# Sparse attention followed by two MLPs: q and k transposed and v interleaved by the host, a second set of score banks, the value product four steps behind

### Which function is being tuned?

```python
# q, k, v: (2, 8, 768, 64) f32, n_global = 8, n_local = 96
scores = q @ k.T / 8
keep   = (key < n_global) | (0 <= query - key < n_local)
bias   = -2.0 ** -(h + 1) * where(global and not local, n_local, |query - key|)   # head h
a      = softmax(where(keep, scores + bias, -1e9))
x      = heads_side_by_side(a @ v)                       # 1536 x 512
h      = x @ w_in                                        # 1536 x 1024
x      = layernorm(h * softmax(h)) * g_ln @ w_out        # 1536 x 512
h      = x @ w1                                          # 1536 x 2048
out    = (max(h, 0) + alpha * min(h, 0)) @ w2            # 1536 x 512
```

### What was edited?

The host hands q and k over as [pair, 128, 768], with the head dimension of two heads on the partitions, and v with the two heads of a pair side by side, so the loads write the operands directly. The transposes of q and k and their four copies per step disappear; a small ScalarE copy per pair (`glob_keys`) repeats the global keys. Scores of odd steps go to a second bank, so scores wait for the maxima of the step before the last one. The scale moves into the maximum instruction. The value product runs four steps behind, and its copy moves from ScalarE to VectorE. The distance tables and the first biases are made ahead of the branch. Sums are inverted in the same step instead of the next one. Weight loads are issued earlier, GpSimd's splits have new places, the down product goes by blocks of `w_out` as they arrive, and the second MLP's `w2` is split while the last down product runs.

```diff
-            def qk_transposes(s):
-                ...
             def scores(m):
-                pe.wait_ge(qT_ready, m + 1)
-                pe.wait_ge(kT_ready, m + 1)
+                if u == 0:
+                    pe.wait_ge(first_in[m], 32)
+                elif i0 == 0:
+                    pe.wait_ge(qk_in[par], 32 * ((u + 1) // 2))
+                if i0 == 0:
+                    pe.wait_ge(glob_ready, u + 1)
                 ...
-                wait(pe, max_done, 2 * m)
+                wait(pe, max_done, 4 * (m if m == STEPS - 1 else m - 1))
...
-            qk_transposes(0)
-            qk_transposes(1)
             for m in range(STEPS):
                 scores(m)
-                if m >= 3:
-                    values(m - 3)
-                if m >= 2:
-                    transposes(m - 2)
-                ...
-                if m >= 1 and m + PER_PAIR < STEPS:
-                    qk_transposes(m + PER_PAIR)
+                if m >= LAG_V:            # 4
+                    values(m - LAG_V)
+                if m >= LAG_T:            # 2
+                    transposes(m - LAG_T)
...
 # ScalarE
             for m in range(STEPS):
-                if 2 <= m and m + 2 < STEPS:
-                    evac_q(m + 2)
                 exps(2 * m)
                 exps(2 * m + 1)
-                if m >= 3:
-                    evac_x(m - 3)
-                if m >= 2:
-                    evac_p0(m - 2)
+                if m % PER_PAIR == PER_PAIR - 1 and m + 1 < STEPS:
+                    glob_keys((m + 1) // PER_PAIR)
+                if m >= LAG_T:
+                    evac_p0(m - LAG_T)
...
 # VectorE
             limits()
-            distances()
+            tables()
+            bias_of(0)
             dve.wait_ge(route_ready, 1)
             with dve.If(...):
                 ...
-            tables()
-            evac_k(0)
-            evac_k(1)
-            bias_of(0)
...
             for m in range(STEPS):
-                if 2 <= m and m + 2 < STEPS:
-                    evac_k(m + 2)
-                if m >= 1:
-                    inverses(m - 1)
                 maxes(2 * m)
                 maxes(2 * m + 1)
-                ...
-                if m >= 2:
-                    evac_p1(m - 2)
+                if m >= LAG_V:
+                    evac_x(m - LAG_V)
+                inverses(m)
+                if m >= LAG_T:
+                    evac_p1(m - LAG_T)
+                if m in (1, 4, 7):
+                    bias_of(m // 3 + 1)
...
 # GpSimd
-            for g in range(GROUPS):
+            for g in range(GROUPS - 1):
                 pool.wait_ge(x2_evac, 2 * (g + 1))
                 for m in range(2):
                     split_x(g, m)
+            for f in range(K1):
+                if f < K1 - 1:
+                    pool.wait_ge(wo_free, f + 1)
+                else:
+                    pool.wait_ge(x2_done, 2 * GROUPS)
+                split_w2(f)
+            pool.wait_ge(x2_evac, 2 * GROUPS)
+            for m in range(2):
+                split_x(GROUPS - 1, m)
...
 # TensorE, end of the first MLP
             hidden(0)
+            ln_transposes(GROUPS - 1, 1)
             hidden(1)
-            ln_transposes(GROUPS - 1, 1)
             down(GROUPS - 1)
```

More of the change, by code:

```diff
@@ L13, in attention_then_two_mlps @@
     P = 128
-    B, H, S, D = q.shape
-    DM = H * D
+    PAIRS, _, S = q.shape
+    D = P // 2
+    DM = w_in.shape[0]
+    H = DM // D
+    B = 2 * PAIRS // H
     F1 = w_in.shape[1]
     F2 = w1.shape[1]
-    PAIRS = B * H // 2
     TILES = S // P
@@ L35, in attention_then_two_mlps @@
     PER_PAIR = TILES // 2
+    LAG_T, LAG_V = 2, 4
     ROWS = WIN // 2
@@ L154, in attention_then_two_mlps @@
         rel_i = at("rel_i", XH + 16384, [P, 2, TW], i32)
-        rel = at("rel", XH + 16384 + 2688, [P, 2, TW])
+        far = at("far", XH + 16384 + 2688, [P, TW])
         pr = at("pr", XH + 16384, [P, PR, 2, WIN])
@@ L162, in attention_then_two_mlps @@
         g_key_i = at("g_key_i", WK + 20480, [P, S], i32)
-        g_q, g_k, g_v, g_qT, g_kT, g_pT, g_p, g_key, g_glob, g_rel = (
+        g_q, g_v, g_qT, g_kT, g_pT, g_p, g_key, g_glob, g_rel = (
             at(f"g_{name}", M1 + 32768 + 4 * S * n, [P, S])
-            for n, name in enumerate(("q", "k", "v", "qT", "kT", "pT", "p", "key", "glob", "rel")))
+            for n, name in enumerate(("q", "v", "qT", "kT", "pT", "p", "key", "glob", "rel")))
         g_loc, g_dist, g_keep, g_fill = (
@@ L181, in attention_then_two_mlps, with sps @@
         banks = [ctx.enter_context(nc.psum_tensor(f"bank{n}", [P, 2, 512], f32)) for n in range(4)]
-        sps = [[banks[0][:, j, WIN * e:WIN * (e + 1)] for j in range(2)] for e in range(2)]
         ptps = [banks[1][:, h, :].rearrange("p (e j n) -> p e j n", e=2, j=2) for h in range(2)]
         ops = [banks[2][:, n, 0:2 * P].rearrange("p (e n) -> p e n", e=2) for n in range(2)]
-        qps, kps = (banks[3][:, w, 0:2 * P] for w in range(2))
+        def sps(m, e, j):
+            bank = banks[3 if m % 2 and m < STEPS - 1 else 0]
+            return bank[:, j, WIN * e:WIN * (e + 1)]
         hps = [banks[n][:, :, :].rearrange("p a n -> p (a n)") for n in (3, 0)]
@@ L194, in attention_then_two_mlps @@
         g_ops = banks[2][:, 0, 0:P]
-        g_tps = [banks[3][:, n, 0:S // 2] for n in range(2)]
         gps = [banks[n][:, w, :] for n in (3, 0) for w in range(2)]
@@ L214, in attention_then_two_mlps @@
         tab_step, bias_made = sem("tab_step"), sem("bias_made")
-        qkt_done, qT_ready, kT_ready = sem("qkt_done"), sem("qT_ready"), sem("kT_ready")
+        glob_ready = sem("glob_ready")
         s_done, max_done, exp_done = sem("s_done"), sem("max_done"), sem("exp_done")
@@ L225, in attention_then_two_mlps @@
         tr_done, lnh_ready, lnl_ready = sem("tr_done"), sem("lnh_ready"), sem("lnl_ready")
-        x2_done, x2_evac = sem("x2_done"), sem("x2_evac")
+        x2_done, x2_evac, wo_free = sem("x2_done"), sem("x2_evac"), sem("wo_free")
         g_done, gneg_done, gw_done, gh_ready, gl_ready = (sem("g_done"), sem("gneg_done"), sem("gw_done"),
@@ L236, in wait, with regions @@
                 eng.wait_ge(s, value)
+        def regions(u):
+            return kT[:, u % 2, REG:].rearrange("p (r c) -> p r c", c=REG)
         block = ctx.enter_context(nc.Block())
@@ L243, in load_qk @@
                 par = u % 2
[L245 to L248, removed]
+                wait(sp, s_done, PER_PAIR * (u - 1))
+                sp.dma_start(qT[:, par, :], q[u, :, :]).then_inc(qk_in[par], 16)
+                sp.dma_start(regions(u)[:, :, GLOB:REG], k[u, :, :].rearrange("p (t n) -> p t n", n=P))\
+                  .then_inc(qk_in[par], 16)
             def load_v(u):
@@ L253, in load_v @@
                 wait(sp, pv_done, PER_PAIR * (u - 1))
[L254 to L263, removed]
+                vu = v[u, :, :, :, :]
+                glob = vu[0:GLOB // 2, 0:1, :, :].to_broadcast([GLOB // 2, TILES, 2, P])
+                for dst, before, cur in zip(vw, BEFORE, (HALF, P)):
+                    r = before // 2
+                    sp.dma_start(dst[0:r, par, 1:TILES, :, :], vu[HALF - r:HALF, 0:TILES - 1, :, :])\
+                      .then_inc(v_in[par], 16)
+                    sp.dma_start(dst[r:r + GLOB // 2, par, :, :, :], glob).then_inc(v_in[par], 16)
+                    sp.dma_start(dst[r + GLOB // 2:ROWS, par, :, :, :], vu[0:cur // 2, :, :, :])\
+                      .then_inc(v_in[par], 16)
             def load_weights(raw, w, arrived, n):
@@ L272, in _ @@
             for m in range(PER_PAIR):
[L273 to L276, removed]
+                toks = slice(2 * P * m, 2 * P * (m + 1))
+                sp.dma_start(qT[:, 0, toks], q[0, :, toks]).then_inc(first_in[m], 16)
             sp.wait_ge(zeros_ready, 1)
             load_v(0)
+            load_qk(1)
             sp.dma_start(gcol[:, :], g_ln).then_inc(vec_in, 16)
             sp.dma_start(acol[:, :], alpha).then_inc(vec_in, 16)
+            load_weights(wi_raw, w_in, wi_in, 0)
             for u in range(PAIRS - 1):
@@ L283, in _ @@
                     load_qk(u + 2)
+                if u + 1 < PARTS:
+                    load_weights(wi_raw, w_in, wi_in, u + 1)
+                else:
+                    load_weights(wo_raw, w_out, wo_in, u + 1 - PARTS)
                 load_v(u + 1)
[L285 to L288, removed]
             def load_w1(n):
@@ L316, in _ @@
                                     base=0, pattern=[[-1, P]], channel_multiplier=1).then_inc(ident_ready, 1)
[L318 to L321, removed]
             nc.gpsimd.memset(rel_i[:, 0, :], -1)
@@ L347, in _ @@
                            channel_multiplier=0).then_inc(iota_done, 1)
+            nc.gpsimd.memset(kT[:, :, 0:REG], 0.0)
+            for par in range(2):
+                for dst, before in zip(vw, BEFORE):
+                    last = nc.gpsimd.memset(dst[0:before // 2, par, 0, :, :], 0.0)
+            last.then_inc(zeros_ready, 1)
```

(208 more changed lines are left out.)

22 lines of the change are left out of this document (2 added, 20 removed).

### Where does the old version spend its time?

The page is one execution under the profiler, slowest core; times in us unless marked ns, Lnnn a source line. Parts: engine busy times, 40 slices in busy tenths (PEclk is TensorE's granted clock), DMA queues, the critical chain, the costliest instruction groups (busy, mean ns, idle before and its releaser), DMA issues.

```text
span 524.1 us, 9250 instructions
## 1 busy us (share of the span) xinstructions
PE 500.2 (95%) x3576; PEld 425.8 (81%) x3576; DVE 269.0 (51%) x705; ACT 152.6 (29%) x398; POOL 183.3 (35%) x261
## 2 busy tenths in 40 slices
PE   4699998999999999999989999999999999999997
PEld 4487777788989898998968888888888888888885
DVE  3686768766867666575244634343343433434331
ACT  1488786644242242333010101002010112101102
POOL 4248778889996201202099940000000000000000
PEclk8699999999999999999989999999999999999999
DMA  8767986606000000035200000002000002000002
GB/s 166 140 154 183 205 190 142 218 20 242 1 0 1 2 0 1 2 122 200 82 0 1 0 1 0 1 0 80 1 0 1 0 2 78 3 0 0 1 0 82
DMA packets 49713, 30.43 MB, mean 58 GB/s; under 512 B 27392, under 2 KB 42496, under 8 KB 49664
## 3 DMA queue, kind: packets, MB, share of 16 engines
q1 hardware_dynamic: 47888, 29.38, 21.0%
q10 hardware_dynamic: 1776, 0.39, 0.4%
HBM read 26.62 MB, written 3.15 MB: 57 GB/s over the span
## 4 chain that ended last, share of the span: by engine, by line
PE 83%; DVE 5%; SPq 4%; DMA 3%; issue 3%; ACT 2%; DVEq 0%; ACTq 0%
PE bank L667 25%; PE bank L649 24%; PE bank L573 13%; PE bank L550 10%; PE bank L495 3%; PE bank L476 3%; DMA kraw<-in_k 2%; PE bank L464 2%; PE bank L562 2%; PE bank L447 1%; SPq L262 1%; SPq L259 1%; ACT pr L696 1%; DVE lnl L1081 1%; DMA lim_i<-in_n_global 1%
## 5 line engine op out<-in xcount | busy, mean ns | idle before, releaser
L1134 DVE TENSOR_SCALAR gw<-bank,acol 128x512 f32<-128x512 f32 x48 | 36.0, 750 | 148.2 <-PE bank L649 148.0
L846 ACT ACTIVATE gh<-gw 128x512 fp32r<-128x512 f32 x48 | 30.2, 632 | 216.2 <-DVE gw L1136 216.2
L667 PE MATMUL bank<-w2h,gh 128*128 128x512 f32 x192 | 75.5, 393 | 2.0 <-issue 2.0
L667 PE MATMUL bank<-w2h,gl 128*128 128x512 f32 x192 | 75.3, 392 | 0.0
L667 PE MATMUL bank<-w2l,gh 128*128 128x512 f32 x192 | 75.3, 392 | 0.0
L649 PE MATMUL bank<-xh,w1h 128*128 128x512 f32 x192 | 74.8, 390 | 0.0
L649 PE MATMUL bank<-xl,w1h 128*128 128x512 f32 x192 | 74.7, 389 | 0.0
L649 PE MATMUL bank<-xh,w1l 128*128 128x512 f32 x192 | 74.7, 389 | 0.0
L573 PE MATMUL bank<-lnh,woh 128*128 128x256 f32 x192 | 54.5, 284 | 1.8 <-DVE lnl L1081 1.8
L573 PE MATMUL bank<-lnl,woh 128*128 128x256 f32 x192 | 54.3, 283 | 0.0
L573 PE MATMUL bank<-lnh,wol 128*128 128x256 f32 x192 | 54.3, 283 | 0.0
(11 more groups left out here) (108 smaller groups left out, 876.7 us busy)
## 6 DMA issues: line engine op xcount, KB each, us to landing
w_raw<-in_moe_w_in SPq DMA_DIRECT2D x4, 1024.0 KB, 7.0
w_raw<-in_moe_w_out SPq DMA_DIRECT2D x4, 1024.0 KB, 9.4
vw<-in_v SPq DMA_DIRECT2D x16, 192.0 KB
out<-ostg SPq DMA_DIRECT2D x12, 256.0 KB, 2.2
qraw<-in_q SPq DMA_DIRECT2D x14, 192.0 KB, 4.3
kraw<-in_k SPq DMA_DIRECT2D x14, 192.0 KB, 4.9
wi_raw<-in_moe_w_in SPq DMA_DIRECT2D x4, 512.0 KB, 4.6
wo_raw<-in_moe_w_out SPq DMA_DIRECT2D x4, 512.0 KB, 6.6
```

What stands on the lines that cost most here:

```text
L667: last = nc.tensor.matmul(ops2[t], y[n % GRING][:, P * t:P * (t + 1)], w[:, f, :], start=(f == 0 and y is gh and w is w2h), stop=(f == K2 ...
L846: nc.scalar.activation(gh[n % GRING][:, :], gw[:, n % 2, :], ACT.Copy).then_inc(gh_ready, 1)
L1134: nc.vector.tensor_scalar(dst, src, 0.0, acol[:, f:f + 1], ALU.min, ALU.mult).then_inc(gneg_done, 1)
```

### What were the times without the change?

| | |
|---|---|
| median of 3 runs | 526.4 us (526.37 to 527.07) |
| profiled execution, its own time | 525.9 us |
| its span in the trace | 524.1 us, granted TensorE clock 0.984 |
| busy share: TensorE, VectorE, ScalarE, GpSimd | 95%, 51%, 29%, 35% |
| one exponential (four in a step) | 424 ns on ScalarE |
| one normalisation (four in a step) | 411 ns on GpSimd |
| one output copy of attention (ScalarE) | 0.26 to 0.27 us |
| DMA queue q1 | 29.38 MB, 47,888 packets |

### What was predicted before the run?

The prediction took TensorE to bound the kernel almost everywhere; 526.4 us less 11.5 in the attention loop, 2.5 ahead of it and 3 at the MLP handover made 509.4, forecast as 509 us, between 502 and 517.

### Did it help?

New time over old: 0.9873, so faster.

The changed kernel takes 518.75 us (median of 6 runs, 518.05 to 522.73) against 526.74 us (6 runs of the kernel before, the 3 above among them): the ratio is 0.9873, with a 95% interval of 0.9846 to 0.9899. It is 1.3% faster, where 3.3% was forecast, and lies above the range. The profiled execution took 521.64 us, 2.9 above the median, with a span of 519.8 us and a granted clock of 0.963 (0.984 before; 0.960 to 0.974 in the six runs).

A forecast was written before the change was run, and what follows sets the result against it.

The forecast's parts named there:

- the handover: Where the first MLP passes to the second: earlier w2 split and moved transposes fill 3 of TensorE's 3.5 idle us.
- the loop's price: Attention loop: a step falls from 3.65 us to an estimated 3.15, saving 11.5 us over 23 steps.
- strongest counter-case: Attention loop: serial VectorE and ScalarE work takes about 4.2 us a step, ending near 534 us; chance of slower 0.04.
- The start: Ahead of the attention loop: tables and first q and k transposes out of the way, saving 2.5 of 4.1 us.

### Why was the prediction wrong?

The forecast was 509 us, with 502 to 517 as range; measured were 518.75. The direction was right and the gain less than half.

The main cause: the attention part gained about 1 to 3 us where 14 were forecast (11.5 in the loop and 2.5 ahead of it), because two waits of TensorE for other engines took the place of the work that was removed. With both waits taken out, by copying the global keys one step earlier and inverting the sums one step later, the kernel took 511.15 us, 7.6 less. What was gained is mostly the handover's: with the handover to the second MLP put back and everything else as changed, the kernel took 525.65 us, 0.9984 of the time before with an interval that holds 1. The 1 to 3 us are an estimate: 1.1 us are left in the medians with the handover put back (525.65 against 526.78 for the kernel before, measured beside it), and 2.9 remain of the 8.0 us if the handover has its 5.1 from the profiled executions.

The step that failed is the loop's price: "TensorE's 2.90 but an estimated 3.15" us a step, 11.5 us saved over 23 steps. TensorE's work per step is indeed 2.85 us at full clock. The mean step in the profile was 3.83 us (in an execution 2.9 us above the median), and 3.66 in the run with the handover put back, against 3.64 before. Two things hold it there, one that the estimate priced too low and one that it left out:

- VectorE now inverts the sums in the same step, so it stands waiting for the last exponential (14.9 us in 19 waits). Maxima, exponentials, inversion and copy form a ring, which took 3.1 to 3.8 us a round where it set the pace. The prediction named this ring as its strongest counter-case, at 4.2 us a step, but its forecast of 3.15 gave it too little room.
- At each new pair the scores wait for ScalarE's copy of the global keys, which stands in its queue behind the exponentials of the step just scored (8.1 us in seven waits). This voids the second bank of scores just where a pair ends. The prediction's sum has no term for this copy.

Neither is the cause by itself. The key copy moved one step earlier alone gave 518.11 us, and TensorE's waits for VectorE's copy of the probabilities rose from 2.2 to 13.1 us. The inversion moved one step later alone gave 519.03, and the seven waits for the key copy stayed, at 8.7 us. Both together gave 511.15 us, a mean step of 3.06 and scores 2.85 us apart where nothing waits. So without these two waits the loop keeps to the forecast of 3.15. That 511.15 us then lies within 2.2 us of the forecast total is partly luck: the handover gave some 2 us more than forecast, and a late load of values and the lower clock after it cost some 4 us at the loop's end (6.72 instead of 2.93 us from the last scores of the loop to the first MLP product).

The clock adds to it. In the changed kernel, where TensorE had waited 2.1 us at the start of the fourth pair, the next step ran at 1.2 GHz and took 5.1 us instead of 2.85; with both edits the clock stayed at full speed between 30 and 80 us.

The start was sized about right: 2.5 us were forecast, and the scores of the fifth step came 2.9 us sooner (27.94 instead of 30.86); in four other kernels with the same start they came 0.9 to 2.9 us sooner. In the changed kernel's profile it was then lost in the loop: the next 18 steps took 68.9 us instead of 65.5.

The handover was right in mechanism and sized too small: 3 us were forecast for the idle time alone. TensorE idles 0.5 instead of 3.5 us between 240 and 280 us, and the first output product, which ran at the lower clock after that idle time, takes 2.72 instead of 4.57 us. In the profiles the time from the first MLP product to the end fell from 424.05 to 420.0 us, although one value product more now stands behind that point, since the values run four steps behind (the kernel before, then the changed one, at the end of the attention part):

```profile
118.15 1.11 PE bank L495 x32
...
117.90 2.02 PE bank L508 x64
```

So the handover itself is worth about 4.05 + 0.9 = 5 us, which agrees with the 5.1 us that the profiles show when it is put back.

What stays open: putting the handover back cost 6.9 us in the medians, but only 5.1 in the profiled executions behind the first MLP product. And single executions of the changed kernel differ by up to 4.7 us (518.05 to 522.73), with granted clocks of 0.960 to 0.974, so the attention part's own share of the 8.0 us is known only as small.

### What carries over to other kernels?

Work removed from the busiest engine is gained only if the slowest ring through the other engines is shorter than what is left: write down, for each engine in queue order, what its next instruction waits for, and price the longest ring. A small copy that feeds the next stage belongs in the queue ahead of the long work of this stage, or double buffering ends there. Where two waits cover each other, undoing either alone shows nothing, so test them together before calling both harmless.

### What did the runs show of the hardware?

A VectorE instruction on 128x4 elements took 0.17 us as a rule. In the changed kernel 7 of its 24 took 0.65 to 0.83 us, and each of these began while GpSimd was in a subtraction and ended 0.02 to 0.03 us after it. The timeline has both:

```profile
57.23 0.17 DVE L992 TENSOR_SCALAR den<-rsum 128x4 f32<-128x4 f32 x1 [0.58 <-ACT pr L696]
...
59.89 1.27 POOL L363 TENSOR_TENSOR wil<-wi_raw,wih 128x512 fp32r<-128x512 f32 x1
...
60.36 0.82 DVE L992 TENSOR_SCALAR den<-rsum 128x4 f32<-128x4 f32 x1 [0.82 <-ACT pr L696]
```

The slow one ends at 60.36 + 0.82 = 61.18 us, and the subtraction at 59.89 + 1.27 = 61.16. This is the difference between the rounds of 3.13 and 3.80 us when the key copy is early: a weight split on GpSimd lengthens VectorE's ring by 0.67 us. The Trainium skill's page "SBUF — State Buffer", section "Who interferes with whom", says that VectorE in a two-port mode, which it says a `tensor_scalar` can enter, shares a pair of ports with GpSimd, and that whichever issues first keeps it for its whole instruction while the other is blocked; the trace agrees, with 0.82 against 0.17 us, though no run here shows the mode.

TensorE's wait at the run-time branch was 9.6 us in the kernel with both loop edits, whose first loads ran at 180 to 350 GB/s between 8 and 15 us, and 6.3 us when its large loads were held back; in the changed kernel it was 5.0 us without the hold and 6.1 with it. In all eight traces a transfer on the DMA queue that the profile lists as "q8 instruction" is seen 2.6 to 3.2 us ahead of TensorE's first work behind the branch, read to a quarter of a us: with both edits at 12.25 us for scores at 15.29, with the loads held at 9.5 for 12.08. The Trainium skill's page "Runtime: NRT & Kernel Launch", section "Instruction fetch mechanics", says that a taken branch out of the fetched window must first load the target's instructions by DMA; these transfers agree with that, though the traces do not say which engine they serve.
